# Other token block widths in a two-layer gated network behind channel attention: 512 x 5 and 448 in place of 480, 512 x 4, 480

## What was changed

One line gives the widths of the six pairs of a batch; every slice and every transfer follows from it. The sum, 3008 tokens for one of a pair's two blocks, and the largest width, 512, are as before.

```diff
-    WIDTHS = (480, 512, 512, 512, 512, 480)
+    WIDTHS = (512, 512, 512, 512, 512, 448)
     N = max(WIDTHS)
     PAIRS = PER_BATCH // 2
```

## The computation

```python
qn = q / (norm(q, axis=1) + 1e-6);  kn = k / (norm(k, axis=1) + 1e-6)
a = softmax(kn.transpose(0, 2, 1) @ qn / tau)      # 256 x 256 per batch
x = (v @ a).reshape(12032, 256)
h = x @ w_in                                        # 256 -> 2048
x = (h - tanh(h)) @ w_out                           # 2048 -> 256
gate = 1 / (1 + exp(-(x @ w_gate)))                 # 256 -> 1536
out = (gate * (x @ w_val)) @ w2_out                 # 1536 -> 256
```

## Baseline

| quantity | value |
|---|---|
| time, median of 3 runs | 2175.64 us (2173.88 to 2175.86) |
| profiled execution, its own time | 2175.89 us |
| profiled execution, span | 2173.8 us |
| TensorE matmul busy | 2157.6 us, 99% |
| weight load busy | 1811.4 us, 83% |
| VectorE busy | 1411.9 us, 65% |
| ScalarE busy | 1301.8 us, 60% |
| GpSimd busy | 319.9 us, 15% |
| chain that ended last | PE 97% |
| mean granted clock | 0.996 |

### Its profile

One profiled execution on the slowest core, in us unless ns is written; L12 is line 12 of the kernel. 1 busy time (PEld: TensorE's weight loads), 2 busy tenths in 40 slices (PEclk: granted clock), 3 DMA queues, 4 the chain that ended last, 5 costly groups with the idle time before them and its releaser, 6 DMA issues.

```text
span 2173.8 us, 27824 instructions
## 1 busy us (share of the span) xinstructions
PE 2157.6 (99%) x9653; PEld 1811.4 (83%) x9653; DVE 1411.9 (65%) x2143; ACT 1301.8 (60%) x2202; POOL 319.9 (15%) x473
## 2 busy tenths in 40 slices
PE   9999999999999999999999999999999999999999
PEld 8788888888888888888888888888888888888887
DVE  5676666667766665666656777777776666666654
ACT  4676666566665564555557666666676545555554
POOL 0442121211670000000044000000067000000000
PEclk9899999999999999999999999999999999999999
DMA  9101212112120010110111101101112101011000
GB/s 312 41 20 58 68 39 68 46 60 72 40 67 32 7 39 0 40 38 1 62 39 53 38 1 39 39 1 38 58 41 66 38 0 39 1 39 38 1 20 19
DMA packets 58844, 93.55 MB, mean 43 GB/s; under 512 B 4432, under 2 KB 36432, under 8 KB 58704
## 3 DMA queue, kind: packets, MB, share of 16 engines
q1 hardware_dynamic: 58704, 91.77, 12.6%
HBM read 67.11 MB, written 24.64 MB: 42 GB/s over the span
## 4 chain that ended last, share of the span: by engine, by line
PE 97%; DMA 1%; POOL 1%; ACT 1%; DVE 0%; issue 0%; SPq 0%; ACTq 0%; DVEq 0%
PE ring L347 51%; PE acc L347 41%; PE acc L541 2%; PE ring L541 2%; PE ring L607 1%; DMA raw<-x_kept 1%; PE acc L607 0%; PE acc L565 0%; DMA qk_raw<-k 0%; POOL w L499 0%; POOL wo L507 0%; ACT out_sb L981 0%; DVE work L1210 0%; ACT w L825 0%; POOL w_raw L488 0%
## 5 line engine op out<-in xcount | busy, mean ns | idle before, releaser
L347 PE MATMUL ring<-xp,w 128*128 128x512 f32 (+1 forms) x5040 | 1273.3, 387 | 2.8 <-DVE work L1210 2.7
L347 PEld LDWEIGHTS ring<-xp,w 128*128 128x128 f32 x5040 | 945.0, 188 | 185.1 <-DVE work L1210 4.6
L347 PE MATMUL acc<-gp,wo 128*128 128x512 f32 (+1 forms) x4032 | 1033.5, 386 | 1.5 <-ACT out_sb L981 0.7
L347 PEld LDWEIGHTS acc<-gp,wo 128*128 128x128 f32 x4032 | 755.9, 188 | 147.8 <-issue 1.5
L1210 DVE TENSOR_TENSOR work<-ring,work 128x512 f32<-128x512 f32 (+1 forms) x240 | 163.2, 680 | 251.7 <-PE ring L347 250.8
L959 ACT ACTIVATE gp<-work 128x512 fp32r<-128x512 f32 (+1 forms) x144 | 89.7, 623 | 322.4 <-DVE work L1236 322.4
L1202 DVE TENSOR_TENSOR ring<-ring,work 128x512 f32<-128x512 f32 (+1 forms) x240 | 165.1, 688 | 164.3 <-PE ring L347 162.8
L1256 DVE TENSOR_TENSOR gp<-work,gp 128x512 fp32r<-128x512 f32 (+1 forms) x240 | 169.5, 706 | 101.5 <-ACT gp L959 91.6
L1261 DVE TENSOR_TENSOR gp<-work,gp 128x512 fp32r<-128x512 f32 (+1 forms) x240 | 164.8, 687 | 102.7 <-ACT gp L967 102.7
L890 ACT ACTIVATE work<-ring 128x512 f32<-128x512 f32 (+1 forms) x240 | 141.1, 588 | 108.2 <-PE ring L347 108.2
L884 ACT ACTIVATE ring<-ring 128x512 f32<-128x512 f32 (+1 forms) x240 | 137.5, 573 | 17.8 <-PE ring L347 1.4
(11 more groups left out here) (102 smaller groups left out, 1594.4 us busy)
## 6 DMA issues: line engine op xcount, KB each, us to landing
raw<-v_t SPq DMA_DIRECT2D x16, 512.0 KB, 5.2
x_kept<-out_sb SPq DMA_DIRECT2D x16, 512.0 KB, 3.0
raw<-x_kept SPq DMA_DIRECT2D x16, 512.0 KB, 5.0
out_t<-out_sb SPq DMA_DIRECT2D x16, 512.0 KB, 2.9
wo_raw<-w_out SPq DMA_DIRECT2D x28, 256.0 KB, 3.0
qk_raw<-q SPq DMA_DIRECT2D x24, 256.0 KB, 2.6
qk_raw<-k SPq DMA_DIRECT2D x24, 256.0 KB, 3.0
qk_raw<-q SPq DMA_DIRECT2D x15, 384.0 KB, 3.7
```

Of the source, the lines that this page charges most:

```text
L347: ins = nc.tensor.matmul(out, w[c][a], x[c][d], start=first and n == 0, stop=last and n == len(terms) - 1, skip_group_check=True)
```

## A guess before measuring

The prediction took TensorE to bound the kernel everywhere after the start. Growing matmuls cost 15.9 us and shrinking ones give 13.5 us back, +2.4 us in all, so 2178.0 us, range 2172.5 to 2191.5.

## Timing with the edit

Run time stayed within half a per cent, down by 0.18%.

| | before | after |
|---|---|---|
| time, median of 20 runs each | 2175.06 us (2172.75 to 2178.43) | 2170.64 us (2169.49 to 2174.08) |
| ratio, 95% interval | | 0.9982 (0.9976 to 0.9989) |
| span of the profiled execution | 2173.8 us | 2168.9 us |
| its own time | 2175.89 us | 2171.1 us |

The change is 0.18% faster, about 4 us. Of the page after, these lines answer to the earlier trace rows: the counts of instructions are the same, and VectorE and ScalarE have the same work.

The account below looks back on a forecast made before the run.

Parts of the forecast that it names:

- the growing ones: In L347, 1512 matmuls going from 480 to 512 columns: claimed 10.5 ns more each, 15.9 us in all.
- The step that failed: In L347, 1512 matmuls going from 480 to 448 columns: claimed 8.9 ns saved each, 13.5 us back.
- The way to the faster side: At the 448-column matmuls of L347: the full 13.3 ns of 32 columns saved each, giving 2171.3 us.
- The strongest rival: At L347's matmuls: weight load plus gap sets 215.4 ns, so 448 columns save nothing, 2191.5 us; no separate chance given.

## Review

### Why the prediction was wrong: the next step down saved 14 ns, not 9

The prediction was 2178.0 us, in a range from 2172.5 to 2191.5; it came to 2170.64 us. Point by point:

- TensorE bounds the kernel, and the count of matmuls and the sum of columns stay, so that only the price of one matmul by width matters: right. Both kernels have 9653 matmuls and TensorE busy for 99% of the span. Five pairs of 512 with the one of 448 in the middle or first gave ratios of 0.9971 and 0.998 to the kernel before, where the change gave 0.9982; with the two pairs of 480 moved to the middle the ratio was 0.9997. Neither the last pair nor the borders carry the gain (the tail after the last products gave 0.3 us).
- A matmul costs 225.9 ns at 512 columns and 215.4 at 480, so the growing ones cost 15.9 us: nearly right. By start times (the distance is from the start of one matmul to that of the next) it is 226.7 and 216.7, 10.0 ns and 15.1 us. The prediction divided a window by its count, which includes matmuls that had begun before the window.
- **The step that failed** is the size of the saving from 480 to 448: "As the saving seems to shrink with the width, I take 8.9 ns, 13.5 us back". It was a guess from one step of widths, 512 to 480, carried on as a curve. Between 480 and 448 a matmul became 14.1 ns cheaper (216.7 to 202.6), more than the 13.3 ns of its columns: 21.3 us back where all four passes (two batches, two layers) get it, and 19.9 us as run, since one pass of 360 matmuls had 206.6 ns. Less 15.1 us that is -4.8 us; the medians differ by 4.4.
- The way to the faster side, the full 13.3 ns of the columns saved and 2171.3 us, was nearly what happened. The range ended at 2172.5, so it left out a case that the prediction itself had named.
- The strongest rival was a floor: that the weight load sets the distance at 480, and 448 columns save nothing. It is false, since 448 columns ran at 202.6 ns.

The main cause of the measured gain is the price of each width over its columns: going from 480 to 512 added 10.0 ns to a matmul, and going from 480 to 448 took 14.1 ns off. Taking the columns at 2.4 GHz (the granted clock is 1.00 in these stretches) off the distances of all runs leaves the table below. Among them are one with the widths 512, 508, 504, 500, 496 and 488, 15 us slower than the kernel before, and one with 512, 512, 496, 464, 512 and 512, 4.5 us faster.

| columns | distance, ns (range of the passes) | less columns / 2.4 GHz |
|---|---|---|
| 512 | 226.7, in the first pair of a phase up to 227.5 | 13.4 to 14.2 |
| 508 | 227.6 | 15.9 |
| 504 | 226.7 to 226.8 | 16.7 to 16.8 |
| 500 | 223.4 to 226.3 | 15.1 to 18.0 |
| 496 | 220.0 to 223.3 | 13.3 to 16.6 |
| 488 | 220.1 to 225.7 | 16.8 to 22.4 |
| 480 | 216.6 to 216.9 | 16.6 to 16.9 |
| 464 | 208.9 to 209.1 | 15.6 to 15.8 |
| 448 | 202.6 to 203.1, two passes 206.5 and 206.7 | 15.9 to 16.4, and 20 |

512 has the smallest surcharge, 13.4 ns, which 496 reaches in half of its passes; the other widths pay 15 to 18 ns, and up to 22. Before, two pairs in six paid 3.3 ns per matmul above 512; after, one pair in six pays about 2.5. The difference, 4.1 ns on 1512 matmuls, is 6.2 us, less 1.4 us for the pass at 206.6 ns. So the 10.0 ns between 480 and 512 did not say that narrow matmuls save ever less; it said that 512 is cheap for its columns and 480 dear. That reading was open from the rows before (225.9 and 215.4 ns, less their columns, are 12.6 and 15.4); the prediction put a price on its outcome and left it out of the range.

The Trainium skill, page "TensorE: Matmul & The Clock Gate", section "Back-to-back issue gap", gives for an isolated matmul at full clock N / 2.4 + 2.5 ns. That is a straight line, and by it the change would be worth nothing. In the streams of these kernels, where each matmul has a weight load of its own, the steps of 32 columns cost 10.0 and 14.1 ns, and what stands over the columns is 13 to 18 ns (up to 22), not 2.5. The measurement decides.

What is shown and what isn't: that the price goes with the width and not with the place is shown by the runs with permuted widths, and that the elementwise engines don't make it is shown at 480 columns, where VectorE's and ScalarE's instructions were cut to 128 columns and their busy time halved, with 325 matmuls in 70 us as before. Why the stream charges 3 ns more beside 512, and why a pass of 448 or 488 sometimes runs some ns slower than another, stays open; the clock is not the reason, since the granted clock was 1.00 in the slow passes too. The flat stretch at 504 to 512 and the near equal prices of 488 and 496 (220.1 ns each, in their better passes) look like a charge in steps of 16 columns. Such steps alone don't give the rest: 6.7 ns per 16 columns down from 220.1 would be 213.4 at 480, 206.8 at 464 and 200.1 at 448, where 216.7, 209.0 and 202.6 were measured.

### What to carry to other kernels

When TensorE is busy throughout and a block of tokens is split in uneven widths, price each width from the distance between starts in a stretch of that width alone, and don't lay a curve through two of them: here 508 cost more than 512, and from 480 to 448 the price fell by more than the columns. In this kernel it paid to fill five of six pairs of blocks to the full 512 columns and leave the rest to one of 448 (4.4 us), or four and the rest to 496 and 464 (4.5 us); six widths close to each other, from 512 down to 488, cost 15 us in 2175. A range should include the outcome in which only the arithmetic of the columns holds.

### What the runs showed of the hardware that was not expected

- A 128x508 fp32r matmul in this stream takes 227.6 ns and a 128x512 one 226.7 ns: fewer columns, more time.
- The same width can run at two prices in one execution: 448 at 203 ns in three passes and at 207 ns in the fourth; 488 at 220 to 221 ns in phase A and at 225.5 to 225.7 ns in phase B. The granted clock was 1.00 in all of them. With permuted widths the 207 moved to another pass or was absent.
- At 480 columns the distances are not even. In the last pair of the kernel before, starts follow each other at 212 or 213 and 221 ns in turn; in the first pair of batch 1's phase A they are mostly 215 to 218 ns, with the same mean of 216.7. At 512 they are 226 or 227 ns where nothing disturbs the stream.
- Halving the busy time of VectorE and ScalarE beside the stream at 480 columns (50.27 to 23.78 us and 43.96 to 22.52 us in 70 us) left its distance at 216.6 to 216.7 ns.
